# The first pair of heads split at full width in a place of its own, and the next pair's splits and moves ahead of later loads

**Profiler page.** One profiled execution on the slowest core, in us unless ns is written; L12 is line 12 of the kernel. 1 busy time (PEld: TensorE's weight loads), 2 busy tenths in 40 slices (PEclk: granted clock), 3 DMA queues, 4 the chain that ended last, 5 costly groups with the idle time before them and its releaser, 6 DMA issues.

```text
span 1107.9 us, 16733 instructions
## 1 busy us (share of the span) xinstructions
PE 1083.1 (98%) x5952; PEld 914.2 (83%) x5952; DVE 647.7 (58%) x1485; ACT 401.9 (36%) x737; POOL 333.9 (30%) x394
## 2 busy tenths in 40 slices
PE   5899999999999999999999999999999999999998
PEld 5677777777778888888899999888888888899997
DVE  5899999999666554454454578733433433433432
ACT  4787877877644232232232232211111111011111
POOL 4788788878965100000000068520000000000000
PEclk9999999999999999999999999999999999999999
DMA  8655645554161000000000023100000010010100
GB/s 167 139 119 120 148 103 125 113 125 115 51 193 36 1 1 1 1 1 1 1 1 1 1 76 114 58 20 1 22 17 1 1 38 1 1 39 1 29 1 29
DMA packets 103937, 55.61 MB, mean 50 GB/s; under 512 B 63920, under 2 KB 93616, under 8 KB 103856
## 3 DMA queue, kind: packets, MB, share of 16 engines
q1 hardware_dynamic: 102672, 54.26, 19.9%
q10 hardware_dynamic: 1184, 0.30, 0.1%
HBM read 30.93 MB, written 4.72 MB: 32 GB/s over the span
## 4 chain that ended last, share of the span: by engine, by line
PE 89%; DVE 6%; ACT 2%; issue 1%; DMA 1%; SPq 0%; POOL 0%; ACTq 0%; DVEq 0%; POOLq 0%
PE ps_y L1102 33%; PE ps_h L1076 33%; PE ps_scores L974 8%; PE ps_o L1055 7%; PE ps_pt L988 5%; PE ps_rem L916 2%; DVE act_out L821 1%; DVE neg_max L778 1%; DVE g_lo L834 1%; DVE g_hi L831 1%; PE ps_rem L993 1%; ACT mid L663 1%; DVE mid L818 1%; PE ps_scores L928 1%; DMA qk_raw<-in_k_dram 0%
## 5 line engine op out<-in xcount | busy, mean ns | idle before, releaser
L1076 PE MATMUL ps_h<-x_halves,w_late 128*128 128x512 f32 (+1 forms) x1440 | 316.0, 368 | 0.0
L1076 PEld LDWEIGHTS ps_h<-x_halves,w_late 128*128 128x128 f32 x1440 | 263.7, 188 | 36.2
L666 ACT ACTIVATE act_out<-ps_h 128x512 f32<-128x512 f32 (+1 forms) x80 | 44.4, 555 | 330.8 <-PE ps_h L1076 327.6
L1102 PE MATMUL ps_y<-g_hi,w_late 128*128 128x512 f32 (+1 forms) x480 | 146.7, 368 | 2.9 <-DVE g_lo L834 2.9
L1102 PE MATMUL ps_y<-w_late,g_hi 128*128 128x512 f32 x432 | 142.3, 390 | 0.0
L825 DVE TENSOR_TENSOR act_out<-ps_h,act_out 128x512 f32<-128x512 f32 (+1 forms) x80 | 51.0, 638 | 146.1 <-ACT act_out L666 146.1
L831 DVE CAST g_hi<-act_out 128x512 fp32r<-128x512 f32 (+1 forms) x160 | 74.5, 466 | 90.0 <-PE ps_y L1102 86.7
L834 DVE TENSOR_TENSOR g_lo<-act_out,g_hi 128x512 fp32r<-128x512 f32 (+1 forms) x160 | 120.6, 754 | 5.5
L616 ACT ACTIVATE expd<-ps_scores,neg_max 128x576 f32<-128x576 f32 x144 | 102.2, 741 | 56.6 <-DVE neg_max L778 56.4
L778 DVE TENSOR_REDUCE neg_max<-ps_scores 128x1 f32<-128x576 f32 x144 | 103.4, 752 | 29.3 <-PE ps_scores L974 24.7
L453 POOL TENSOR_SCALAR prob<-prob,row_inv 128x576 f32<-128x576 f32 x144 | 105.8, 746 | 39.8 <-DVE row_inv L810 35.9
(11 more groups left out here) (94 smaller groups left out, 1554.8 us busy)
## 6 DMA issues: line engine op xcount, KB each, us to landing
k_stack<-k_stack SPq DMA_DIRECT2D x64, 144.0 KB, 2.5
w_raw<-in_moe_w_in_dram SPq DMA_DIRECT2D x24, 256.0 KB, 2.8
w_raw<-in_moe_w_out_dram SPq DMA_DIRECT2D x24, 256.0 KB, 3.1
qk_raw<-in_k_dram SPq DMA_DIRECT2D x32, 144.0 KB, 3.0
out_dram<-xy SPq DMA_DIRECT2D x18, 256.0 KB, 3.0
qk_raw<-in_q_dram SPq DMA_DIRECT2D x30, 144.0 KB, 3.5
v_keys<-in_v_dram SPq DMA_DIRECT2D x32, 128.0 KB, 2.3
q_stack<-q_low SPq DMA_DIRECT2D x48, 64.0 KB, 2.1
```

The lines of the kernel that those rows point to most:

```text
L1076: last = nc.tensor.matmul(ps_h[:, c % 2, 0:width], w_in_block(w, c, kt), x_halves[:, x, kt, 0:width], start=kt == 0 and (w, x) == (0, 0), ...
L1102: last = nc.tensor.matmul(o, stays, moves, start=c == 0 and (w, g) == (0, 0), stop=c == NC - 1 and (w, g) == (1, 0))
```

**Old kernel.**

| what | value |
| --- | --- |
| time, median of 3 | 1110.31 us (1109.34 to 1112.6) |
| profiled execution | 1109.72 us, span 1107.9 us |
| TensorE (PE) busy | 1083.1 us, 98% of the span |
| VectorE (DVE) busy | 647.7 us, 58% |
| ScalarE (ACT) busy | 401.9 us, 36% |
| GpSimd (POOL) busy | 333.9 us, 30% |
| the chain that ended last | PE 89%, DVE 6%, ACT 2%, issue 1%, DMA 1% |
| granted TensorE clock | 1.00 |

**Task.**

```python
scores = scale * np.matmul(q, k.transpose(0, 1, 3, 2))
thresh = np.max(scores, axis=-1, keepdims=True) - tau
scores = np.where(scores >= thresh, scores, -1000000000.0)
scores = scores - np.max(scores, axis=-1, keepdims=True)
attn = np.exp(scores)
attn = attn / (np.sum(attn, axis=-1, keepdims=True) + 1e-09)
attn_out = np.matmul(attn, v)
...
x = attn_out.transpose(0, 2, 1, 3).reshape(B * S, H * D)
h = x @ w_in
g = np.where(h >= 1, h, np.where(h <= -1, 0.0, (h + 1) ** 2 / 4))
x = g @ w_out
h = x @ w_in2
out = (h - np.tanh(h)) @ w_out2
```

**Change tried.** The first pair's q and k halves are written at full width (both heads at once) into `x_halves`, a tile that the MLP uses later. GpSimd copies the native halves of k into the stack, and the queue moves the others, and of q only the columns that the stacked tiles read. The first two tiles multiply high by high as soon as the high halves are there, then the products with low halves. GpSimd does six of pair 1's nine splits in the step of tile 0 and three in that of tile 2. On the queue, pair 2's loads and then pair 1's moves come before the loads of v, of pair 3 and of the weights. The weight pieces that were split in the steps of the pairs 1 to 13 are split in those of 3 to 15.

```diff
+    FIRST_MOVES = 10 * 16
...
-                return (0, 0, 0, 0, 2, 2, 4, 4, 6)
+                return (0, 0, 0, 0, 0, 0, 2, 2, 2)
...
+        first_k = [x_halves[:, half].rearrange("p k c -> p (k c)")[:, 0:S] for half in range(2)]
+        first_q = [x_halves[:, half].rearrange("p k c -> p (k c)")[:, S:2 * S] for half in range(2)]
...
+            def move_first():
+                for half in range(2):
+                    sp.wait_ge((first_hi_done, first_lo_done)[half], 2)
+                    for head in range(2):
+                        sp.dma_start(k_stack[other(head), 0, head, 1 - half, :].bitcast(F32),
+                                     first_k[half][native(head), :].bitcast(F32)).then_inc(
+                                         first_moved, 16)
+                for half, rows in ((0, native), (1, other)):
+                    sp.wait_ge((first_hi_done, first_lo_done)[half], 4)
+                    for head in range(2):
+                        for cols in q_parts(head, slice(DIRECT_TILES // 2 * P, S)):
+                            sp.dma_start(
+                                q_stack[rows(head), 0, head, q_place(head, cols)].bitcast(F32),
+                                first_q[half][native(head), cols].bitcast(F32)).then_inc(
+                                    first_moved, 16)
...
-            for p in range(NPAIR):
+            move_first()
+            load_qk(2)
+            move_k(1)
+            move_q(1)
+            load_v(0)
+            load_qk(3)
+            load_chunk(0)
+            load_v(1)
+            load_chunk(1)
+            for p in range(2, NPAIR):
                 move_k(p)
-                if 0 < p < NPAIR - 2:
+                if p < NPAIR - 2:
                     load_qk(p + 2)
                 move_q(p)
                 load_v(p)
-                if p == 0:
-                    load_qk(2)
-                if p in (0, 1, 6, NPAIR - 3):
-                    load_chunk((0, 1, 6, NPAIR - 3).index(p))
+                if p in (8, NPAIR - 2):
+                    load_chunk((8, NPAIR - 2).index(p) + 2)
...
-                    pool.wait_ge(q_hi_moved, Q_HI_MOVES * p)
-                    for piece in range(2):
-                        pool.wait_ge(q_lo_moved[piece], Q_LO_MOVES[piece] * p)
-                    if p == 1:
-                        pool.wait_ge(scores_ready, DIRECT_TILES)
+                    if p >= 2:
+                        pool.wait_ge(q_hi_moved, Q_HI_MOVES * (p - 1))
+                        for piece in range(2):
+                            pool.wait_ge(q_lo_moved[piece], Q_LO_MOVES[piece] * (p - 1))
...
-                range(1, NPAIR, 2), ((0, 0), (0, 1), (0, 2), (1, 0), (1, 1), (1, 2), (2, 0)))}
-            DRAIN_SPLITS = {0: (2, 1), 1: (2, 2), 5: (3, 0), 6: (3, 1), 7: (3, 2)}
+                range(3, NPAIR, 2), ((0, 0), (0, 1), (0, 2), (1, 0), (1, 1), (1, 2), (2, 0)))}
+            DRAIN_SPLITS = {1: (2, 1), 2: (2, 2), 5: (3, 0), 6: (3, 1), 7: (3, 2)}
...
+            for half in range(2):
+                pool.wait_ge((first_hi_done, first_lo_done)[half], 2)
+                for head in range(2):
+                    rows = native(head)
+                    nc.gpsimd.tensor_scalar(k_stack[rows, 0, head, half, :], first_k[half][rows, :],
+                                            1.0, 1.0, ALU.mult, ALU.mult).then_inc(native_done, 1)
...
-                src = turn_bank(0, y)
                 if which == 0:
-                    for head in range(2):
-                        rows = native(head)
-                        nc.scalar.activation(k_stack[rows, 0, head, 0, cols], src[rows],
-                                             ACT.Copy).then_inc(first_hi_done, 1)
+                    nc.scalar.activation(first_k[0][:, cols], turn_bank(0, y), ACT.Copy).then_inc(
+                        first_hi_done, 1)
                 else:
-                    nc.scalar.activation(q_high[:, cols], src, ACT.Identity,
+                    nc.scalar.activation(first_q[0][:, cols], turn_bank(0, y), ACT.Identity,
                                          scale=q_scale[:, 0:1]).then_inc(first_hi_done, 1)
...
+                dve.wait_ge(first_hi_done, y + 1)
                 if which == 0:
-                    dve.wait_ge(first_hi_done, 2 * y + 2)
-                    for head in range(2):
-                        rows = native(head)
-                        nc.vector.tensor_tensor(k_stack[rows, 0, head, 1, cols], src[rows],
-                                                k_stack[rows, 0, head, 0, cols],
-                                                ALU.subtract).then_inc(first_lo_done, 1)
+                    nc.vector.tensor_tensor(first_k[1][:, cols], turn_bank(0, y),
+                                            first_k[0][:, cols], ALU.subtract).then_inc(
+                                                first_lo_done, 1)
                 else:
-                    dve.wait_ge(first_hi_done, y + 3)
-                    nc.vector.scalar_tensor_tensor(q_low[:, cols], src, q_scale[:, 0:1],
-                                                   q_high[:, cols], ALU.mult,
+                    nc.vector.scalar_tensor_tensor(first_q[1][:, cols], turn_bank(0, y),
+                                                   q_scale[:, 0:1], first_q[0][:, cols], ALU.mult,
                                                    ALU.subtract).then_inc(first_lo_done, 1)
...
-            def direct_scores(tiles):
-                for x in range(2):
-                    for m, (q_half, k_half) in enumerate(
-                            ((q_high, 0), (q_high, 1), (q_low, 0), (q_low, 1))):
-                        for t in tiles:
-                            rows = native(t % 2)
-                            last = nc.tensor.matmul(
-                                ps_scores[:, 2 * (t % 2) + x, 0:HALF],
-                                q_half[rows, t // 2 * P:(t // 2 + 1) * P],
-                                k_stack[rows, 0, t % 2, k_half, x * HALF:(x + 1) * HALF],
-                                start=m == 0, stop=m == 3)
-                            if (x, m) == (1, 3):
+            def direct_product(t, x, q_half, k_half):
+                rows = native(t % 2)
+                return nc.tensor.matmul(
+                    ps_scores[:, 2 * (t % 2) + x, 0:HALF],
+                    first_q[q_half][rows, t // 2 * P:(t // 2 + 1) * P],
+                    first_k[k_half][rows, x * HALF:(x + 1) * HALF],
+                    start=(q_half, k_half) == (0, 0), stop=(q_half, k_half) == (1, 1))
+            def first_two_scores():
+                for q_half, k_half in ((0, 0), (0, 1), (1, 0), (1, 1)):
+                    if (q_half, k_half) == (0, 0):
+                        pe.wait_ge(first_hi_done, 3)
+                    else:
+                        pe.wait_ge(first_lo_done, (2, 3)[q_half])
+                    for x in range(2):
+                        for t in range(2):
+                            last = direct_product(t, x, q_half, k_half)
+                            if (q_half, k_half, x) == (1, 1, 1):
                                 last.then_inc(scores_ready, 1)
...
+                if n == DIRECT_TILES:
+                    pe.wait_ge(native_done, 4)
+                    pe.wait_ge(first_moved, FIRST_MOVES)
+                elif i == 0 and p:
+                    pe.wait_ge(k_moved, K_MOVES * p)
+                    pe.wait_ge(q_hi_moved, Q_HI_MOVES * p)
+                    pe.wait_ge(q_lo_moved[0], Q_LO_MOVES[0] * p)
+                elif i == 4:
+                    pe.wait_ge(q_lo_moved[1], Q_LO_MOVES[1] * p)
```

More of the change, by code:

```diff
@@ L182, in fused_attention_mlps @@
         pool_passed = sem("pool_passed")
+        native_done = sem("native_done")
+        first_moved = sem("first_moved")
         block = ctx.enter_context(nc.Block())
@@ L348, in load_v @@
                                  v_pair[p, head, rem, :]).then_inc(v_loaded[par], 16)
-            def move_k(p):
-                for head in range(2):
-                    if p == 0:
[L353 to L358, removed]
-                for head in range(2):
[L360 to L366, removed]
+            def move_first():
[13 more added lines that the diff above has]
+                                    first_moved, 16)
@@ L368, in move_q @@
+            def move_k(p):
+                for half, parts in ((0, K_HI_PARTS), (1, K_LO_PARTS)):
+                    for head in range(2):
+                        sp.wait_ge(split_done, NSPLIT * (p - 1) + parts[head])
+                        sp.dma_start(k_stack[other(head), p % 2, head, 1 - half, :].bitcast(F32),
+                                     k_stack[native(head), p % 2, head, half, :].bitcast(F32)
+                                     ).then_inc(k_moved, 16)
             def move_q(p):
[L369 to L372, removed]
+                sp.wait_ge(split_done, NSPLIT * (p - 1) + Q_HI_PARTS)
@@ L378, in move_q @@
                 for piece in range(2):
```

(30 more changed lines are left out.)

**Effect.** The kernel now needs 0.61% less time.

The changed kernel takes 1103.64 us, the median of 6 runs (1103.36 to 1104.33), against 1110.07 us of the kernel before (6 runs, 1109.34 to 1112.6): 6.43 us less, a ratio of 0.9939 with a 95% interval of 0.9929 to 0.9949. The profiled execution took 1103.65 us, its span 1101.9 us.

A forecast was written before the change was run, and what follows sets the result against it. Latency bounds the kernel before about 37 us, TensorE after. Savings of 2.0 + 1.2 + 2.3 = 5.5 us, less 0.5 us for GpSimd's normalising and the weight pieces, gave 1105.3 us, range 1102.5 to 1108.3.

The forecast's parts named there:

- TensorE as the limit later on: After about 37 us TensorE is the limit, busy 49.61 of 50 us, so the start's saving reaches the end nearly whole.
- The first products 2 us earlier: At the start, full-width key splits and products beginning on high halves alone bring first scores about 2 us earlier.
- 1.2 us for pair 2's q rows: Pair 2's loads leave ahead of the load of v, so TensorE's 1.2 us wait for q rows goes.
- a microsecond won or lost: Early TensorE rate, called uncertain: fast rate sooner wins another microsecond, later loses as much.
- 2.3 us for pair 1's moves: GpSimd finishes pair 1's splits by about 21 us, moves land near 27 us, and TensorE's 2.3 us wait goes.
- the way to the other side: Pair 2's moves queue behind other loads, GpSimd falls behind, tile 18 waits some 8 us: 1113.5 us; slower given 0.06.
- 0.5 us off for GpSimd and the weight pieces: Taken off 0.5 us: GpSimd's normalising stands behind four key splits, and weight pieces move to the last pairs.

**Why the prediction was right, and where its reasons were not.**

The prediction was 1105.3 us, with a range of 1102.5 to 1108.3 us; the kernel takes 1103.64 us, 6.43 us less than before. "The lead" below is how much earlier than before VectorE's mask of a tile starts.

**The main cause.** The order of the sync engine's queue is the largest part. With the changed kernel's queue put back into the old order, and all the rest of the change kept, the kernel took 1108.52 us instead of 1103.64 us: 4.9 of the 6.4 us were gone, and TensorE waited 1.5 us for pair 2's q rows and 3.3 us for pair 1's low half of q. The queue issues in order, as its timeline shows. In the old order the load of v and a weight chunk, which nobody needed yet, took 2.3 us and 1.1 us of issue ahead of pair 1's k moves, and its q moves left at 24.3 us instead of 20.2 us. Full DMA engines alone did no harm: with pair 3's loads issued just ahead of the q moves the engines' share was 1.27 instead of 0.45, the q moves left 0.16 us later, and the kernel took 1103.57 us. That the v load and the weight chunk are what does the harm is inferred from these two runs and the issue times; no run put those two back alone.

**TensorE as the limit later on, so that the head start reaches the end: right.** The lead of 6.22 us at tile 8 was still 5.91 us at tile 142, and TensorE was busy 49.66 of 50 us from 50 to 100 us.

**The first products 2 us earlier: right.** They began 2.33 us after the first turning matmul instead of 4.31 us, 1.98 us less; the first load landed 0.15 us later in this execution, and 1.8 us show at tile 0. With the first pair's part left in the changed kernel, and the order and pair 1's split steps put back, the kernel took 1107.61 us, 2.4 us less than the 1110.0 us beside it. The prediction gave two reasons, full-width key splits and products that begin on the high halves alone, and no run parts them. An estimate from the two timelines: q's first low half was done 2.83 us after the first turning matmul instead of 4.16 us, so about 1.3 us are the splits, and the other 0.65 us the earlier begin.

**1.2 us for pair 2's q rows: the wait was right, the term too small.** The lead grew by 1.99 us there. Beyond the wait of 1.17 us, the eight score products behind it took 1.55 us instead of 2.27 us: without the gap TensorE came to its fast rate sooner. So it was in all five traced kernels without that gap (1.43 to 2.08 us), and in none of the three with it (2.27 us). The prediction had named this, as a microsecond won or lost, but left it out of the sum.

**2.3 us for pair 1's moves: the size was right, the reason was not.** The lead grew by 2.43 us. The prediction gave this to GpSimd's splits being done early, "by about 21 us", and so they were (21.84 us). But with the splits early and the old order the wait was 3.3 us; with the splits at their old places and the new order only 0.67 us of it came back. The trace of the kernel before shows it too: the part of q's low half that pair 1's first tile waits for was split by 24.59 us, and its move left at 30.09 us, when the queue came to it; the last split, at 26.73 us, from which the prediction reckoned, was of a part that this tile doesn't read. This is the step that failed. That the 2.3 us came out all the same is in part luck, as the change moved the order along with the splits.

**What the early splits are for.** They were worth 2.3 us all the same: with only the old split steps put back into the changed kernel it took 1105.9 us. Besides the 0.67 us, TensorE waited 1.58 us at tile 18 for pair 2's low half of q. Pair 1's moves had left 1.7 us later and pushed pair 2's first move back by 1.1 us; by its low half the queue was 2.7 us behind, and what added the rest is open. This is the way to the other side that the prediction named (tile 18 waiting for pair 2's moves, 8 us in its telling); the early splits are what keeps the kernel off it. With the old order they brought nothing: 1108.52 us with them, 1107.61 us without. There pair 1's q moves left at 24 us either way, held by the queue and not by the split. With the new order the queue is there in time, and they leave as soon as q's high half is split: at 20.23 us with the early splits and at 21.94 us with the old steps. So the early splits are worth something only behind the new order.

**0.5 us off for GpSimd and the weight pieces: about right in size, wrong in kind.** The lead fell by 0.3 us between the tiles 78 and 142, and no run tells why. But moving the pieces was a condition, not a price: the kernel before with the new order and the pieces at their old places took 1118.06 us, as GpSimd sat 11.7 us waiting for the first weight chunk and TensorE 5.1 us for a normalised tile.

**The sum.** 1.8 + 2.0 + 2.4 - 0.3 us is 5.9 us by the traces and 6.4 us by the medians; the prediction's 5.0 us (2.0 + 1.2 + 2.3 - 0.5) lacked the faster rate (0.7 us) and took off a little too much. The parts don't add up one by one: the new order brought 2.7 us to the kernel before (with the pieces moved), 1.7 us beside the first pair's part, and 4.9 us when the splits were early too.

**What to carry to other kernels.**

On a queue that issues in order, what an engine waits for next goes ahead of loads that are only early, and moving a load means moving the work that waits for it on an in-order engine as well: the order without that second step cost 8 us here. A split or copy that feeds such a queue is judged by when its transfer can leave, and by what the transfer pushes behind it, which may show a whole stage later. When several edits stand in one path, try them in pairs: each of two looked worth 2 us or nothing by itself, and together they were worth more than their sum.

**What the hardware showed beyond this.**

**TensorE's rate and the granted clock.** In the profiled execution of the changed kernel with the old queue order the granted clock is 0.50 (1.2 GHz) from 16 to 24 us, as the windows show (last three columns: clock, DMA share, GB/s):

```profile
16.00:24.00 8.00, 5.04 (x22) 4.75 (x23) 6.11 (x23) 3.55 (x6) 7.37 (x11) 0.50 0.95 228
```

and eight score products in it took 2.26 us. The same eight took 2.26 us in the changed kernel at 18.15 us, where the column shows 1.00:

```profile
16.00:20.00 4.00, 2.01 (x9) 1.88 (x8) 3.45 (x12) 1.34 (x2) 3.61 (x6) 1.00 1.00 227
```

Eight such products took 1.33 us there at 30.32 us. So early in these traces the length of a matmul is the better witness. The Trainium skill, "TensorE: Matmul & The Clock Gate", section "Seeing it yourself", says that the trace's events for this clock have been found unreliable; these rows agree.

When the fast rate came goes with what TensorE did before. With no gap between the scores of the tiles 4 and 5 and the next turning, the eight products of the tiles 6 and 7 took 1.43 to 2.08 us (five of the kernels); with a gap of 1.2 to 1.5 us for pair 2's q rows they took 2.27 us (three of them), and only the next batch of scores came at the fast rate (ten in 1.40 us). It also varies from one execution to the next: in the profiled one with the old split steps the sixteen products of the tiles 2 and 3 took 2.07 us instead of 3.41 us, which put 1.4 us on its lead, though its edit touches nothing ahead of them. So the times above are compared by medians and the waits by their rows.

**Issue and contention.** With the DMA engines full, q's high half took 4.1 us to land instead of 2.3 us (the 144 KB part; with pair 3's loads ahead of it, and in the changed kernel). In the kernel before, its three moves took 3.72 us to issue instead of 1.75 us; but with pair 3's loads just ahead of them, at a share of 1.27, they took 1.80 us, so the share alone doesn't tell how long an issue takes. In the changed kernel the queue stood 1.9 us at its wait for q's high half, with all that stood behind it unissued. The Trainium skill, "DMA: Bandwidth & Descriptors", section "Anatomy of one DMA — SWDGE (gpsimd) path", which describes DMAs issued by GpSimd, says that a semaphore wait happens on the issuing sequencer before dispatch. The trace shows the same for the sync engine's queue.
